# The second product of each expert tile as seven block products of Strassen's scheme, with the gates applied to the rows before they are scattered

## What was changed

The second product of a tile, 256 tokens by 1024 features by 512 columns, is cut in two along each dimension and made as seven block products of 128 tokens by 512 features by 256 columns, each in its own 256 columns of a PSUM bank. VectorE forms the sums of blocks of h, ScalarE and VectorE split them, ScalarE copies three of the products out of PSUM, and VectorE forms the four output blocks by seven additions. The seven blocks of an expert's w2 are formed by four subtractions or additions of 128x1024 and split one by one: for the first expert on GpSimd and VectorE beside the making of x2, for a later one on VectorE between the step that uses the old weights and the next. ScalarE multiplies the rows of x2 by their gate before they are scattered, and the multiplication on y goes.

```diff
@@ -189,20 +194,23 @@
         xq = at("xq", 0, [P, 2, W // Q, P], F32)
-        e1h = at("e1h", 8 * KB + 256, [P, 2, KC, 512], F32R)
+        e1h = at("e1h", 8 * KB, [P, 2, KC, 512], F32R)
         e1l = at("e1l", 36 * KB, [P, 2, KC, 512], F32R)
-        e2h = at("e2h", 64 * KB, [P, 2, KC, DM], F32R)
-        e2l = at("e2l", 92 * KB, [P, 2, KC, DM], F32R)
+        e2h = [at(f"e2h{n}", off * KB, [P, KC, DH], F32R) for n, off in enumerate(E2H_AT)]
+        e2l = [at(f"e2l{n}", off * KB, [P, KC, DH], F32R) for n, off in enumerate(E2L_AT)]
+        tw = [at(f"tw{n}", (24 + 4 * n) * KB, [P, KC, DH], F32) for n in range(3)]
         xth = at("xth", 52 * KB, [P, KC, W], F32R)
-        xtl = at("xtl", 80 * KB + Q, [P, KC, W], F32R)
+        xtl = at("xtl", 80 * KB, [P, KC, W], F32R)
         xt = at("xt", 56 * KB, [P, KC, W], F32)
         stage = at("stage", 131 * KB, [P, 4, 2048], F32)
-        hth = at("hth", 166 * KB, [P, FC, W], F32R)
-        htl = at("htl", 174 * KB, [P, FC, W], F32R)
-        y_out = at("y_out", 182 * KB, [P, 2, DM], F32)
+        hraw = at("hraw", 163 * KB, [P, KC, P], F32)
+        hth = at("hth", 165 * KB, [P, BLOCKS, KC, P], F32R)
+        htl = at("htl", 179 * KB, [P, BLOCKS, KC, P], F32R)
+        hts = at("hts", 179 * KB, [P, BLOCKS, KC, P], F32)
+        sum1, sum7, sum5, sum6 = (at(name, (193 + n) * KB, [P, DH], F32) for n, name in enumerate(("sum1", "sum7", "sum5", "sum6")))
...
                 engine.wait_ge(x_sorted[n], 16 * G * len(range(n, last + 1, 2)))
+
+        def y_bank(n):
+            return (x2p, sct[:, 0, :], sct[:, 1, :], rt, x2p, sct[:, 0, :], rt)[n][:, 0:DH]
+
+        def w2_block(n):
+            low, high = (stage[:, c, :].rearrange("p (k d) -> p k d", d=DM) for c in (2, 3))
+            return (low[:, :, 0:DH], low[:, :, DH:DM], high[:, :, 0:DH], tw[0][:, :, :], tw[1][:, :, :],
+                    tw[2][:, :, :], high[:, :, DH:DM])[n]
+
+        def w2_sum(engine, n):
+            b11, b12, b21, t1, t2, t4, b22 = (w2_block(i) for i in range(BLOCKS))
+            out, one, two, op = ((t1, b12, b11, ALU.subtract), (b12, b22, b12, ALU.subtract),
+                                 (t2, t1, b22, ALU.subtract), (t4, t2, b21, ALU.add))[n]
+            return engine.tensor_tensor(out, one, two, op)
+
+        def w2_low(engine, n):
+            return engine.tensor_tensor(e2l[n][:, :, :], w2_block(n), e2h[n][:, :, :].bitcast(F32), ALU.subtract)
+
+        def h_part(half, tok):
+            return ab4[:, 2 * half:2 * half + 2, :].rearrange("p b (f t) -> p (b f) t", t=W)[:, :, P * tok:P * tok + P]
...
@@ -561,9 +598,13 @@
                     done = sp.value_load(run_i[0:1, bass.ds(t + 1, 1)], min_val=1, max_val=E)
                     e = sp.value_load(exp_i[0:1, bass.ds(t + 2, 1)], min_val=0, max_val=E - 1)
                     with sp.If(new > 0):
-                        for c in range(4):
+                        for c in range(2):
                             sp.wait_ge(lo_split[c], done)
                             load_piece(e, c)
+                        for c in range(2):
+                            for n in ((0, 1), (2, 6))[c]:
+                                sp.wait_ge(e2_lo[n], done)
+                            load_piece(e, 2 + c)
             sp.wait_ge(runs_ready, 1)
...
@@ -678,7 +719,15 @@
                     other_quarters(POS * b + i)
             for b in range(STAGES):
-                pool.wait_ge(gate_ready, b + 1)
+                if b == B - 1:
+                    for c in (2, 3):
+                        pool.wait_ge(stage_in[c], 16)
+                    w2_sum(pool, 0).then_inc(w2_summed, 4)
+                    pool.wait_ge(w2_summed, 4)
+                    w2_sum(pool, 1).then_inc(w2_summed, 1)
+                    pool.wait_ge(x2_done, 2 * (NG - 3))
+                    w2_sum(pool, 2).then_inc(w2_summed, 1)
+                pool.wait_ge(x_scaled, b + 1)
                 pool.wait_ge(dst_ready, b + 1)
                 if b == B - 1:
                     pool.wait_ge(quarters_in[0], 16 * QUARTERS)
@@ -688,11 +737,25 @@
                         out=x_sort, out_offset=bass.IndirectOffsetOnAxis(ap=dst[:, b % 2, g:g + 1], axis=0),
                         in_=slot(G * b + g), in_offset=None, bounds_check=E * CAP - 1,
                         oob_is_err=False).then_inc(x_sorted[b % 2], 16)
+                if b == B - 1:
+                    pool.wait_ge(x2_done, 2 * (NG - 1))
+                    pool.wait_ge(w2_summed, 6)
+                    w2_sum(pool, 3).then_inc(w2_summed, 1)
+                    pool.wait_ge(e2_hi, BLOCKS + 3)
+                    w2_low(pool, 3).then_inc(e2_lo[3], 1)
+
+            sorted_through(pool, B - 1)
+            for n in (4, 5):
+                pool.wait_ge(e2_hi, BLOCKS + n)
+                w2_low(pool, n).then_inc(e2_lo[n], 1)
+            sorted_through(pool, B)
+            pool.wait_ge(e2_hi, BLOCKS + 6)
+            w2_low(pool, 6).then_inc(e2_lo[6], 1)
             def step(t, r, s, more):
                 pool.wait_ge(meta_copied, t + 1)
                 pool.value_load(run_i[0:1, bass.ds(t, 1)], min_val=1, max_val=E)
-                for half in range(2):
+                for half in (1, 0):
                     n = 2 * r + half
...
@@ -903,37 +966,40 @@
                     if f % 4 == 0:
                         pe.wait_ge(lo_split[f // 4], runs)
-                    if f % 2 == 0 and not (isinstance(t, int) and t == 0):
-                        pe.wait_ge(htl_ready, 4 * (t - 1) + f // 2 + 1)
+                        if not (isinstance(t, int) and t == 0):
+                            pe.wait_ge(htl_ready, BLOCKS * t - (1 if f else 3))
                     fs = slice(P * (f % 4), P * (f % 4) + P)
                     to = ab[f // 4][:, (f % 4) // 2, W * (f % 2):W * (f % 2) + W]
                     for c in range(KC):
                         mm = split(to, e1h[:, f // 4, c, fs], e1l[:, f // 4, c, fs], xth[:, c, :],
                                    xtl[:, c, :], c == 0, c == KC - 1)
-                    if f % 2:
+                    if f % 4 == 3:
                         mm.then_inc(h_done, 1)
                     if between:
                         between(f)
-            def mul_y(t, runs, between=None):
-                for half, bank in enumerate((x2p, rt)):
-                    if not (isinstance(t, int) and t == 0):
-                        pe.wait_ge(y_ready[half], t)
-                    elif half:
-                        pe.wait_ge(dst_ready, STAGES)
-                    else:
-                        pe.wait_ge(xr_ready, 2 * NG)
-                    rows = slice(P * half, P * half + P)
-                    for f in range(FC):
-                        if half == 0 and f % 4 == 0:
-
-                            pe.wait_ge(lo_split[2 + f // 4], runs)
-                        if half == 0 and f % 2 == 0:
-                            pe.wait_ge(htl_ready, 4 * t + f // 2 + 1)
-                        mm = split(bank[:, :], hth[:, f, rows], htl[:, f, rows], e2h[:, f // 4, f % 4, :],
-                                   e2l[:, f // 4, f % 4, :], f == 0, f == FC - 1)
-                        if between:
-                            between(half, f)
+            def mul_y(t, runs):
+                begun = not (isinstance(t, int) and t == 0)
+                for n in range(BLOCKS):
+                    if n == 0:
+                        pe.wait_ge(*((d_ready, t) if begun else (xr_ready, 2 * NG)))
+                    if n == 1 and begun:
+                        pe.wait_ge(y_ready[1], t)
+                    if n == 2 and begun:
+                        pe.wait_ge(c11_ready, t)
+                    if n == 3:
+                        pe.wait_ge(*((y_ready[0], t) if begun else (dst_ready, STAGES)))
+                    if n == 4:
+                        pe.wait_ge(u_ready, 3 * t + 1)
+                    if n == 5:
+                        pe.wait_ge(u_ready, 3 * t + 2)
+                    if n == 6:
+                        pe.wait_ge(u_ready, 3 * t + 3)
+                    pe.wait_ge(e2_lo[n], runs)
+                    pe.wait_ge(htl_ready, BLOCKS * t + n + 1)
+                    for c in range(KC):
+                        mm = split(y_bank(n), hth[:, n, c, :], htl[:, n, c, :], e2h[n][:, c, :], e2l[n][:, c, :],
+                                   c == 0, c == KC - 1)
                     mm.then_inc(y_done, 1)
...
                 act.wait_ge(stage_in[c], 16 * runs)
-                act.activation((e1h if c < 2 else e2h)[:, c % 2, :, :].rearrange("p c f -> p (c f)"),
+                act.activation(e1h[:, c, :, :].rearrange("p c f -> p (c f)"),
                                stage[:, c, :], ACT.Copy).then_inc(hi_split[c], 1)
+
+            def hi_w2(runs, n):
+                if n in (0, 2):
+                    act.wait_ge(stage_in[2 + n // 2], 16 * runs)
+                if n in SUM_OF:
+                    act.wait_ge(w2_summed, 4 * runs + SUM_OF[n])
```

(237 more changed lines are left out.)

## What the kernel has to compute

```python
def _moe2_ref(x, modality_id, w_gate, modality_bias, w1, w2):
    ...
    logits = x @ w_gate + modality_bias[modality_id]
    e_idx = np.argmax(logits, axis=1)
    ...
    gate_w = probs[np.arange(N), e_idx]
    for e in range(E):
        mask = e_idx == e
        h = np.maximum(x[mask] @ w1[e], 0.0)      # 512 -> 1024
        out[mask] = gate_w[mask, None] * (h @ w2[e])   # 1024 -> 512
```

## Baseline

| | before |
|---|---|
| time, median of 3 runs | 1150.81 us (1150.35 to 1151.98) |
| profiled execution, its own time | 1154.14 us |
| span of the profiled execution | 1152.3 us |
| PE busy | 1131.3 us (98%) |
| DVE busy | 648.7 us (56%) |
| ACT busy | 399.3 us (35%) |
| POOL busy | 396.0 us (34%) |
| granted clock of TensorE, mean of the span | 0.998 |
| stores of y (L699), one for 128 rows | 38 |
| loads of 1 MB of expert weights (L514), four for an expert | 8 |

### One profiled run, no edit

How to read it: one execution, slowest core, us unless ns; L and a number is a source line. 1 busy time by engine, 2 the same in 40 slices (tenths; PEclk the granted TensorE clock), 3 DMA queues, 4 the chain that set the end, 5 groups by cost and what they waited for, 6 DMA issues and landing times.

```text
span 1152.3 us, 29587 instructions
## 1 busy us (share of the span) xinstructions
PE 1131.3 (98%) x11930; PEld 1062.9 (92%) x11931; DVE 648.7 (56%) x1136; ACT 399.3 (35%) x906; POOL 396.0 (34%) x356
## 2 busy tenths in 40 slices
PE   9998999999999999999999999999999999999998
PEld 7778999899999999999999999999899899989987
DVE  0899888798988974662433345633333444433333
ACT  1666464555546552333222334211111132111111
POOL 2356676677767645550121112310010001011011
PEclk9999999999999999999999999999999999999999
DMA  9856372645636333442354348451121521121111
GB/s 342 306 174 172 84 207 84 195 126 151 183 94 193 85 84 111 116 127 89 129 164 132 130 129 257 141 173 38 48 61 36 182 55 38 36 64 46 36 51 41
DMA packets 120208, 141.45 MB, mean 123 GB/s; under 512 B 18592, under 2 KB 89376, under 8 KB 120096
## 3 DMA queue, kind: packets, MB, share of 16 engines
q1 hardware_dynamic: 61136, 84.57, 24.6%
q10 hardware_dynamic: 53040, 36.29, 10.9%
q0 software_dynamic: 5920, 19.03, 4.2%
HBM read 92.99 MB, written 47.38 MB: 122 GB/s over the span
## 4 chain that ended last, share of the span: by engine, by line
PE 54%; DMA 1%; POOL 0%; issue 0%; ACT 0%; ACTq 0%; DVE 0%; POOLq 0%; DVEq 0%
PE ab L718 6%; PE ab L717 6%; PE ab L719 6%; PE x2p L717 6%; PE x2p L719 6%; PE x2p L718 6%; PE rt L718 6%; PE rt L717 6%; PE rt L719 6%; DMA g_rows<-gst 1%; POOL gst L655 0%; DMA out<-y_out,tok_c 0%; ACT gh L1095 0%; DVE y_out L1828 0%; ACTq L1084 0%
## 5 line engine op out<-in xcount | busy, mean ns | idle before, releaser
L718 PE MATMUL ab<-xtl,e1h 128*128 128x256 f32 x608 | 170.5, 280 | 0.0
L717 PE MATMUL ab<-xth,e1h 128*128 128x256 f32 x608 | 169.4, 279 | 0.0
L719 PE MATMUL ab<-xth,e1l 128*128 128x256 f32 x608 | 169.2, 278 | 0.0
L699 POOL DMA_INDIRECT out<-y_out,tok_c x38 | 37.2, 978 | 374.9 <-DVE y_out L1828 374.3
L1300 ACT ACTIVATE hth<-ab 128x512 fp32r<-128x512 f32 x76 | 45.5, 599 | 274.5 <-PE ab L719 274.5
L1803 DVE SCALAR_TENSOR_TENSOR htl<-ab,hth 128x512 fp32r<-128x512 f32 x76 | 52.4, 691 | 154.8 <-ACT hth L1300 154.6
L718 PEld LDWEIGHTS ab<-xtl,e1h 128*128 128x128 f32 x608 | 114.4, 188 | 0.7
L717 PEld LDWEIGHTS ab<-xth,e1h 128*128 128x128 f32 x608 | 114.1, 188 | 0.8
L719 PEld LDWEIGHTS ab<-xth,e1l 128*128 128x128 f32 x608 | 114.2, 188 | 0.0
L1437 DVE TENSOR_TENSOR gl<-gr,gh 128x1024 fp32r<-128x1024 f32 x36 | 45.2, 1256 | 117.1 <-ACT gh L1095 117.1
L1022 ACT ACTIVATE pb<-pb,rc 128x72 f32<-128x72 f32 x320 | 83.2, 348 | 55.0 <-DVE rc L1372 54.6
(11 more groups left out here) (202 smaller groups left out, 3331.1 us busy)
## 6 DMA issues: line engine op xcount, KB each, us to landing
gr<-g_rows SPq DMA_DIRECT2D x36, 512.0 KB, 3.6
kv<-in_v SPq DMA_DIRECT2D x24, 512.0 KB, 5.1
xq<-x_sort SPq DMA_DIRECT2D x84, 128.0 KB, 2.6
qt<-in_q ACTq DMA_DIRECT2D x38, 256.0 KB, 4.3
kv<-in_k SPq DMA_DIRECT2D x16, 576.0 KB, 5.2
g_rows<-gst ACTq DMA_DIRECT2D x72, 128.0 KB, 2.8
g_rows<-gst ACTq DMA_DIRECT2D x36, 256.0 KB, 3.3
stage<-in_moe_w SPq DMA_DIRECT2D x8, 1024.0 KB, 8.9
```

The costliest lines, as they stand in the source:

```text
L699: pool.indirect_dma_start(out=out, out_offset=bass.IndirectOffsetOnAxis(ap=tok_c[:, n:n + 1], axis=0), in_=y_out[:, half, :], in_offset=No ...
L717: pe.matmul(outp, lh, rh, start=first, stop=False)
L718: pe.matmul(outp, lh, rl, start=False, stop=False)
L719: return pe.matmul(outp, ll, rh, start=False, stop=last)
```

## On the chip

The edit cost 2.0% of the run time.

The changed kernel takes 1174.07 us (median of 4 runs, 1173.36 to 1175.63) against 1150.81 us: 1.0202 times as long, 95% interval 1.0185 to 1.022. It is slower by 23 us; the interval lies clear of no change.

The account below looks back on a forecast made before the run. TensorE, busy for 98% of the span, was taken to bound the expert tiles. The sum was 1150.8 - 19.5 (gain) + 11.5 (change of expert) + 3.5 (start) = 1146.3 us; predicted 1146 us, range 1139 to 1154.

Parts of the forecast that it names:

- the charge for the start: At the first tile, block splits on GpSimd and VectorE's tables may cost some 3.5 us.
- The gain: In y of each tile, 48 wide matmuls become 84 narrow ones, saving about 1.0 us, 19.5 us over 19 tiles.
- The change of expert: Once, VectorE's w1 low parts and eleven passes delay the next tile, and w1's split comes later: 11.5 us charged.
- a later w1: At the change of expert, ScalarE's w1 split starts later, behind the copies of products, and costs 1.5 us more.
- No new stall in an ordinary step: In ordinary steps, sums and splits of h, passes of about 0.65 us, were expected to cause no new stall.
- The low part of the fourth block: The tightest split of h in an ordinary step; it should be ready just before its product starts.
- The strongest way to a slower kernel: Fourth block's low part 0.6 us late in every step, 19 times, with a 7 us dearer start: 1161 us.
- Scaling rows on ScalarE: Multiplying the rows by their gate was said to fit into ScalarE's idle time, with no charge in the sum.

## Review

### Why the prediction was wrong

The forecast was 1146 us, faster by 4.5 us; the kernel takes 1174 us, slower by 23 us.

**Main cause: in the first tile GpSimd's passes over the weight blocks shut VectorE out.** The failed step is the charge for the start. The prediction put 3.5 us down for it, for block splits on GpSimd and tables on VectorE, with nothing for one engine holding up the other. The start cost 18.5 us beyond what an ordinary step takes: 3.1 us in the making of x2 and 15.4 us in the first tile (37.0 us against 21.6). A VectorE pass over eight numbers took 7.52 us instead of 0.15 and ended with GpSimd's third pass in a row, and a copy of 128x8 took 5.07 us instead of 0.17. TensorE then waited 9.5 us for the low part of a block of h. With GpSimd's eight passes cut to 32 columns and all waits kept, the kernel took 1162.9 us, 11.2 us less. With nothing left out, but VectorE's tables moved behind the block sums, a block pass of 0.69 us met GpSimd in their place and took 5.24 us; the kernel took 1172.7 us, in part because the tables then delayed the transposes. Put at its measured size, this term alone moves the sum from 1146 to 1161 us.

The Trainium skill, in "SBUF — State Buffer", section "Who interferes with whom", says that a VectorE instruction with two inputs in SBUF contends with a GpSimd instruction that reads SBUF, and that the one that comes second is blocked fully. The trace agrees with the first half: 128x2048 with both inputs in SBUF took 4.14 us beside GpSimd and 2.29 us without, while transposes with one input took 2.25 us beside a GpSimd pass and 2.21 us before, and passes that read PSUM kept their 0.7 us. In one thing the trace goes further than the Trainium skill: the blocked pass waited not for one GpSimd instruction but for three. Which came second cannot be read from the rows: the pass over eight numbers is recorded as starting at 741.80 us, ahead of GpSimd's 742.32.

Some 7 us of the start did not come back with GpSimd's passes cut: the first two steps still took 51.6 us against 44.4 us before. One part is seen in that trace: VectorE idled 7.9 us for rows, because the change put the transposes, which wait for the rows of the next tile, ahead of the block sums, and TensorE waited 2.2 us for the sums. For the rest there is no run.

**The gain was half of what was forecast.** The step was: 48 matmuls at 0.227 us become 84 at 0.117, 1.0 us a tile, 19.5 us in all. Measured, an ordinary step fell from 22.15 to 21.60 us, 0.55 us, and the 15 ordinary steps gave 8.1 us; over all 19 tiles that would be 10.4. The term was mis-sized by 9 us. The distance of 0.117 us was read from h, in a kernel whose y is 512 columns wide. With all matmuls narrow both products ran at 0.120 us: y 10.08 us instead of 9.85, and h 11.52 instead of 11.25. A run of the old kernel, with its y made of 256-column matmuls and nothing else changed, shows that the width of y is enough for this: h slowed to 0.120 us from the third tile on and the kernel took 1169.0 us against 1150.2 for the old kernel beside it. How it comes about is not shown. In that run the second tile's h, behind a narrow y, was still at 0.117 us, and in the changed kernel the first tile's h was at 0.120 us before any y was made. In the old kernel the narrow width alone costs 5.7% of y (11.52 against 10.9 us) and 2.4% of h; seven products instead of eight save 12.5% of the narrow y.

**The change of expert: the cause was forecast rightly, the size nearly.** The prediction charged 11.5 us, for eleven passes of VectorE ahead of the next tile's block sums and a later w1. The two steps took 56.6 us, 13.4 us more than two ordinary ones. With the eleven passes cut the kernel took 1166.0 us, 8.1 us less. The wait for w1 was 1.6 us, against 1.5 forecast. Both long waits also lowered the clock. The granted clock was 0.74 in the stretch 740 to 760 us, 0.88 from 960 to 980 and 0.87 from 980 to 1000 us, and behind each wait matmuls started 0.21 us apart, that is at the 1.2 GHz level, at least the twelve of the third block in the first tile and the twelve of the first block at the change; against 0.120 us a dozen of them costs 1.1 us. The forecast had no term for it, and it is inside the sums above.

**No new stall in an ordinary step: right.** TensorE has no wait in any of the 15. The low part of the fourth block, which the prediction called the tightest, ends at 778.72 us, and the block's first matmul starts at 779.05 us. The strongest way to a slower kernel that was named, this part late by 0.6 us in every step, did not come about.

**Scaling rows on ScalarE: forecast as free, neither shown nor refuted.** Of the 3.1 us that x2 lost, 2.2 came back with GpSimd's passes cut. The other 0.9 us are hardly more than this stretch differs between runs of the same code (211.1 to 211.9 us in three of them), and no run leaves the scaling alone.

The terms as measured, on the prediction's own terms (a gain in all 19 tiles, and what the rest took beyond it): -10.4 for the gain, +13.4 for the change of expert, +18.5 for the start, and +1.4 for the end, where more additions stand behind the last product, make +22.9 us (22.8 by the two timelines, the rest is rounding). The forecast had -19.5, +11.5, +3.5 and nothing, -4.5 us. Of the miss of 27.4 us, 15.0 lie in the start, 9.1 in the gain, 1.9 in the change of expert and 1.4 in the end.

### What to carry to other kernels

Before work is given to GpSimd "in parallel", list what VectorE does in those microseconds. Here a pass that reads two SBUF tiles, though of eight numbers, and a copy within SBUF waited for three and for two GpSimd passes in a row, while passes from PSUM and transposes ran on. A saving of matmuls that halves their width must be priced at the distance that a stream of only such matmuls shows (here 0.120 us for 256 columns, more than half of the 0.227 us of 512), and the products around it must be priced anew (h here lost 0.27 us a tile). Work that comes once, at the start or at a change of weights, has to be laid against the gain of all steps: here 8 us in 15 steps against 30 us in a start and one change.

### What the runs showed of the hardware

- GpSimd's passes in a row could shut VectorE out for all of them: one pass waited through three (742.32 to 749.30 us), a copy through two (730.63 to 735.40). But VectorE also got in between two of them, at about 717.0 and at 721.4 us, and GpSimd's next pass then took 4.34 and 3.45 us instead of 2.40. What decides between the two stays open.
- The distance between the same matmuls has two values. In one trace of the kernel before, products of 256 columns stand at both (timeline of TensorE; the first two rows are 12 matmuls apart, the last two 11):

```profile
500.07 0.28 PE L717 MATMUL x2p<-xh,wh 128*128 128x256 f32 x1
...
501.47 0.28 PE L717 MATMUL rt<-xh,wh 128*128 128x256 f32 x1
...
511.57 0.28 PE L717 MATMUL rt<-xh,wh 128*128 128x256 f32 x1
...
512.89 0.28 PE L719 MATMUL rt<-xh,wl 128*128 128x256 f32 x1
```

That is 1.40 / 12 = 0.117 us and 1.32 / 11 = 0.120 us, with a granted clock of 1.00. What puts TensorE on one or the other stays open. The runs show that in the undisturbed steps h stood at 0.117 us in the kernel before, whose y is of 512 columns, and at 0.120 us in all five kernels whose y had 256. The exceptions are the first two tiles of the old kernel with the narrow y, whose h stood at 0.117 us.
